# Moving three operand tiles of an attention and mixture-of-experts kernel to other SBUF addresses

## What was changed

Tiles are put in another order; nothing else is touched. A tile's size is counted per partition. `to_row_512` is 32 bytes and lies ahead of xT_w, which moves 32 bytes up. `before`, `gate_32` and `bias_b` (256, 128 and 64 bytes) come ahead of w3T_even, w3T_odd and uT_w, which move 448 bytes up. By the declared sizes, with each tile taking a multiple of 32 bytes, xT_w lay 32 bytes short of a multiple of 512 from the first large tile (w12), and uT_w and w3T 64 bytes past one; now all of them lie at a multiple, as w12, w_fold, ew, uT_hi and uT_lo did already. The first large tile itself begins 128 bytes past a multiple of 512. "The grid" stands below for these places. The small tiles between shift with them.

```diff
             x_out = sb("x_out", [P, DM], F32, early)
+            sb("to_row_512", [P, 8], F32, early)
             with ExitStack() as startup:
...
         row_out = sb("row_out", [P, 2, ROW])
+        before = sb("before", [P, P], BF16)
+        gate_32 = sb("gate_32", [P, 32])
+        bias_b = sb("bias_b", [P, 2, E])
 
         with ExitStack() as startup:
             raw = sb("raw", [P, RAW, CH], F32, startup)
...
         unread = sb("unread", [P, DM], BF16)
-        gate_32 = sb("gate_32", [P, 32])
         gate_sb = sb("gate_sb", [P, KD, E])
...
         ident = sb("ident", [P, P])
-        before = sb("before", [P, P], BF16)
         ones = sb("ones", [P, P], BF16)
...
         token_no = sb("token_no", [P, TILES])
-        bias_b = sb("bias_b", [P, 2, E])
         bias_t = sb("bias_t", [P, TILES, E])
```

## What the kernel has to compute

```python
scores = np.where(keep, scale * np.matmul(q, k.transpose(0, 1, 3, 2)), -1e9)   # B=4 H=8 S=768 D=64
a = softmax(scores)
x = np.matmul(a, v)                      # reshaped to 3072 x 512
x = ((x @ w1) * (x @ w2)) @ w3 @ w_out   # 512 -> 1024 -> 1024 -> 512
logits = x @ w_gate + modality_bias[modality_id]
e_idx = np.argmax(logits, axis=1)
for e in range(8):
    mask = e_idx == e
    h = np.maximum(x[mask] @ ew1[e], 0.0)
    out[mask] = gate_w[mask, None] * (h @ ew2[e])
```

## Where the time went without the edit

| what | value |
|---|---|
| time, median of 3 | 878.01 us (877.99 to 878.91) |
| the profiled execution | 878.74 us, span 877.1 us |
| TensorE busy (matmul) | 854.4 us, 97%, 7372 matmuls |
| TensorE busy (weight load) | 770.6 us, 88% |
| VectorE / ScalarE / GpSimd busy | 660.2 / 448.8 / 363.2 us |
| granted TensorE clock | 9 tenths or more in all 40 slices, mean 0.999 |
| 300 to 550 us: TensorE / VectorE / GpSimd busy | 246.67 / 195.51 / 159.08 us of 250 |
| chain that ended last | PE 57%; DVE 18%; issue 8%; POOL 7%; ACT 6% |

### One profiled run, no edit

The page is one execution under the profiler, slowest core; times in us unless marked ns, Lnnn a source line. Parts: engine busy times, 40 slices in busy tenths (PEclk is TensorE's granted clock), DMA queues, the critical chain, the costliest instruction groups (busy, mean ns, idle before and its releaser), DMA issues.

```text
span 877.1 us, 21594 instructions
## 1 busy us (share of the span) xinstructions
PE 854.4 (97%) x7372; PEld 770.6 (88%) x7372; DVE 660.2 (75%) x1428; ACT 448.8 (51%) x1135; POOL 363.2 (41%) x433
## 2 busy tenths in 40 slices
PE   7999999999999999999999999999999999999996
PEld 6788998988998988998988988989899999999994
DVE  6777777886887887888887884447877777777774
ACT  3455445645645736645636635343355555555555
POOL 2451237657647757648658657321100000000001
PEclk9999999999999999999999999999999999999999
DMA  8644723234234224234224222062471113511111
GB/s 234 200 141 161 253 85 116 91 94 132 62 99 128 89 99 131 62 106 121 85 94 127 65 94 86 13 228 61 146 241 48 48 48 96 191 48 48 48 49 37
DMA packets 100935, 94.38 MB, mean 108 GB/s; under 512 B 52078, under 2 KB 75120, under 8 KB 100848
## 3 DMA queue, kind: packets, MB, share of 16 engines
q1 hardware_dynamic: 95648, 79.33, 30.3%
q0 software_dynamic: 4192, 13.66, 4.2%
q10 hardware_dynamic: 1008, 0.27, 0.1%
HBM read 67.73 MB, written 25.58 MB: 106 GB/s over the span
## 4 chain that ended last, share of the span: by engine, by line
PE 57%; DVE 18%; issue 8%; POOL 7%; ACT 6%; SPq 2%; DMA 2%; POOLq 0%; DVEq 0%; ACTq 0%
ACT scores L1567 4%; PE misc L369 3%; PE misc L370 3%; PE misc L368 3%; PE acc_a L374 3%; PE acc_a L376 3%; PE acc_a L375 3%; PE acc_b L374 3%; PE acc_b L376 3%; PE acc_b L375 3%; POOL padding L994 2%; PE attn L368 2%; POOL product_a L994 2%; PE attn L370 2%; PE attn L369 2%
## 5 line engine op out<-in xcount | busy, mean ns | idle before, releaser
L1066 POOL DMA_INDIRECT out<-row_out,ids_i x24 | 25.4, 1058 | 221.0 <-DVE row_out L2301 209.4
L942 POOL TENSOR_TENSOR scores<-scores,row_inv 128x256 f32<-128x256 f32 x96 | 65.1, 699 | 112.2 <-DVE row_inv L2121 112.2
L1541 ACT ACTIVATE ew<-raw_e 128x1024 fp32r (+1 forms) x92 | 93.3, 1051 | 12.4 <-issue 10.8
L374 PE MATMUL acc_a<-xT_w,w 128*128 128x384 f32 x256 | 88.4, 345 | 1.6 <-issue 1.3
L374 PE MATMUL acc_b<-xT_w,w 128*128 128x384 f32 x256 | 88.1, 344 | 0.7 <-DVE ab L2173 0.4
L376 PE MATMUL acc_a<-xT_w,w 128*128 128x384 f32 x256 | 86.2, 337 | 0.0
L376 PE MATMUL acc_b<-xT_w,w 128*128 128x384 f32 x256 | 86.2, 337 | 0.0
L375 PE MATMUL acc_b<-xT_w,w 128*128 128x384 f32 x256 | 86.2, 337 | 0.0
L375 PE MATMUL acc_a<-xT_w,w 128*128 128x384 f32 x256 | 86.2, 337 | 0.0
L1567 ACT ACTIVATE scores<-scores,neg_max 128x132 f32<-128x132 f32 x192 | 75.1, 393 | 15.2 <-DVE neg_max L2111 15.2
L1541 ACT ACTIVATE uT_w<-ab 128x384 fp32r<-128x384 f32 x64 | 33.2, 519 | 84.7 <-DVE ab L2173 84.7
(11 more groups left out here) (407 smaller groups left out, 2960.1 us busy)
## 6 DMA issues: line engine op xcount, KB each, us to landing
raw_e<-in_moe_w SPq DMA_DIRECT2D x24, 512.0 KB, 8.1
raw<-in_moe_w SPq DMA_DIRECT2D x16, 512.0 KB, 5.7
gate_rows<-gate_T SPq DMA_DIRECT2D x30, 256.0 KB, 4.3
v_nat<-in_v SPq DMA_DIRECT2D x24, 256.0 KB, 3.2
x_mid<-x_out SPq DMA_DIRECT2D x24, 256.0 KB, 2.1
x_in<-x_mid SPq DMA_DIRECT2D x24, 256.0 KB, 2.6
x_in<-routed SPq DMA_DIRECT2D x96, 64.0 KB, 1.9
q_nat<-in_q SPq DMA_DIRECT2D x80, 64.0 KB, 2.2
```

The lines of the kernel that those rows point to most:

```text
L374: pe.matmul(o, w_hi, x_hi, start=start, stop=False, skip_group_check=True)
L942: pool.tensor_tensor(p, p, row_inv[:, at].unsqueeze(2).broadcast_to([P, 4, HALF]), ALU.mult).then_inc(probs_normal, 1)
L1541: return act.activation(o, i, ACT.Copy)
```

## On the chip

The edit hardly moved the run time (+0.18%).

The changed kernel took 879.98 us (median of 16 runs, 878.49 to 882.36), the kernel before in the same rounds 878.72 us (877.61 to 879.83). The ratio is 1.0018 with a 95% interval of 1.0010 to 1.0026: slower by 0.18%, where 1.4% less had been forecast. The profiled execution after took 879.66 us.

What follows compares the result with a forecast made beforehand. TensorE was taken to bound the kernel, busy 854.4 of 877.1 us. Savings of 4.9, 7 and 3.5 us made 15 us on TensorE; 80% counted, 12 us, so 878.0 - 12 = 866 us, range 858 to 876.

Steps and rivals of the forecast that it cites:

- Step 1: 512-column products with w_fold (576) and w3T (192): on the grid each saves 6.4 ns, together 4.9 us on TensorE.
- Step 2: 384-column products with xT_w (1536): their rate per column is equally slow, so each saves 4.5 ns, together 7 us.
- Step 3: 256-column products with uT_w as moving operand (1152): each saves some 3 ns on the grid, together 3.5 us.
- Step 4: Whole run: 80% of TensorE's 15 us, 12 us, shortens it; the rest partly becomes waits for VectorE in the middle stage.
- The way named as strongest to the other side: Pace belongs to the stage, not the address, and moved small tiles cost a little: 878 to 880 us; within 0.2%: 0.12.

## Looking back

### Why the prediction was wrong

The prediction: 866 us (858 to 876), faster with a chance of 0.82. Measured: 879.98 us, 0.18% slower (interval 0.10% to 0.26%).

**The main cause.** The change puts weights and moving operand of every large product at the same place past a multiple of 512, 128 bytes. At that place this is good for products of 512 columns and bad for those of 256. In the expert part the 256-column matmuls went from 117.8 to 120.0 ns, and some 140 of them, which had run at 113.3 ns, went to 120.0 too. That is 3.0 us over the 1131 distances between them, and the expert part, where TensorE sets the time, grew by 2.2 us. Two kernels show it. In the changed kernel, with only the experts' rows in uT_w (the moving operand of these products) put back to 64 bytes beyond the weights' place, from the second unit of rows on, the time fell by 0.31%, to 877.80 us against 879.08 for the kernel before. In the kernel before, with only these rows moved to the weights' place, it rose by 0.28%, to 881.44. The gains of the change were 0.8 us of pace in the fold part (1.3 us with the waits of that trace), and 0.3 us in the last w_fold product; the 2.4 us that the w_fold products saved in the main groups came back as 2.5 us of waits.

**Step 1, right: the 512-column products get faster.** The prediction read 226.4 ns of the one family with both operands alike against 232.9 ns of the others and took the difference to be the address. The w_fold product went to 226.7 ns after its first matmuls, and a small kernel in which TensorE alone runs such products shows 226.7 and 233.3 ns for the same two pairs of places, with all other engines idle. The sum was somewhat too large: 4.9 us forecast, 3.5 us measured (0.8 with w3T, 2.7 with w_fold), as a product needs some matmuls to reach the fast pace (231.7 ns in six steps of one read from the timeline, then 226.7) and the distances across other work gain nothing.

**Step 2, wrong: the slow rate of the other sizes as the same cost.** The prediction divided: 175 ns over 384 columns is 0.456 ns a column, as slow as 232.9 over 512, and so 4.5 ns were to be had from each, 7 us. But a matmul costs its columns and something on top that does not grow with them. With both operands at place 128 and the clock at its full 2.4 GHz (granted 1.00), TensorE alone takes 226.7, 173.5 and 119.9 ns for 512, 384 and 256 columns; less the columns at that clock (213.3, 160.0 and 106.7) that leaves 13.4, 13.5 and 13.2 ns. So 174 ns was the pace of a well placed 384-column matmul already. xT_w moved alone left the kernel at 878.95 us against 879.08 (ratio 0.9998, 0.9989 to 1.0007). A division by the columns is fair only between equal shapes; taking 512/2.4 from 226.4 and adding 160 would have given 173 ns, against a median of 174 ns between the starts in the kernel before: next to nothing to gain. The Trainium skill's "TensorE: Matmul & The Clock Gate", section "Back-to-back issue gap", has this form, columns over 2.4 GHz and a fixed part, with about 2.5 ns of fixed part for an isolated matmul; the form holds here while both operands have the same place, and the fixed part in these streams, with new weights for every matmul, is 13 ns; with the weights at 192 and the moving operand at 128 it is 20 ns at 512 columns (233.1) and 11 at 256 (117.8).

**Step 3, wrong in sign: the 256-column products were to save 3 ns each, 3.5 us.** They lost 2.6 ns each in the mean. The step took "off the grid" for a property of one tile, while what counts is the pair. TensorE alone at 256 columns: same place 119.9 ns, moving operand 64 further 117.8 ns, other pairs down to 113.3 ns. The mean duration of 279 ns before the change gave a warning. 279 - 162 = 117 ns less 106.7 ns leaves 10 ns on top of the columns, less than the 13 ns of the fast 512-column family. By this measure they were placed better than the family that served as the model. Nor was their pace one number: the trace of the kernel before has 113.3 ns for some 140 of them and 117.8 for the others, with both operands at the same places throughout. Why is open; a kernel with the same places and 21 matmuls fewer elsewhere had none at 113.3 ns, and its 256-column products took 0.6 us longer in all than those of the kernel before, so a part of that size of the 3.0 us is not settled by the places.

**Step 4, wrong: 80% of what TensorE saves shortens the run.** In the main groups, the long middle stage, almost nothing did. TensorE is busy 485.2 of 490.8 us there, which looks like a limit. Yet with 21 matmuls (4.9 us) left out of the w_fold products of that stage, and all tiles in their old places, the stage stayed at 490.9 us and the kernel gained 1.2 us (0.4 to 2.0). The start of the product that waits for VectorE's sink_probsT came 2.6 us later in sum, measured from the matmul before it; in the changed kernel 1.1 us. Waits for VectorE are thus about half of what takes the time back in these two. With the experts' rows put back, where the w_fold products saved as much, it was 0.5 of 2.0 us. The rest was not traced to one wait: modelled matmul ends hide part of every short wait, and the stage itself varied by 1.2 us between two traces with the same code in it.

**The way named as strongest to the other side** had the time right (878 to 880 us) by luck, as its mechanism is wrong. The pace does not belong to the stage, as TensorE alone shows. The moved small tiles are not the loss: with them moved and only the experts' rows put back the kernel was faster than before (877.80 us). VectorE's subtraction into uT_w, 830 ns before and 850 after, took 849 ns there.

### What to carry to other kernels

Before a pace is called slow, take the columns at the granted clock away and compare what is left, among equal shapes; a rate per column makes short matmuls look worse than they are. The place of an operand is judged against the place of the other operand and for the number of columns, not against a grid: try pairs in a small kernel with TensorE alone (it showed the paces of both kernels, 226.7, 233.3, 173.5, 117.8 and 120.0 ns, though not the 113.3 ns that one pair also had), let each pair run in before it is read, and place each use of a tile by its own view where a tile serves two shapes. And an engine that is busy 99% of a stage need not set its length; leaving out a few of its instructions there tells what a saving would be worth.

### What the runs showed of the hardware

- The distance between fp32r matmuls with new weights each depends on the places of the two operands past a multiple of 512 bytes, taken together, by up to 7.7 ns (226.6 to 234.3) at 512 columns and 6.9 ns (113.3 to 120.2) at 256, with nothing else running. The Trainium skill's "TensorE: Matmul & The Clock Gate", section "Step-by-step: what each phase is for", describes two independent read ports, so that loading the next weights takes no bandwidth from the running matmul. On that picture alone the place of the weights would make no difference to the stream; here it slows down or speeds up with that place (233.1 ns at 192, 226.7 at 128, moving operand at 128). What conflicts inside was not shown.
- Weights at places 256 apart gave the same rows of the table within 0.1 ns (128 and 384). A pair that is good for 512 columns need not be so for 256: 128 and 128 is the best at one and among the worst at the other.
- The pace needs some matmuls to settle after the operands change: up to ten distances of 224 to 236 ns before a steady 226.7. And it is not fixed by the places alone: with weights at 128 and moving at 192 the kernel before ran 256 columns at 113.3 ns in one stretch and at 117.8 in all others.
- A mean duration can fall by 2 ns (337 to 335, xT_w) while the starts keep their distance and the kernel its time.
- VectorE's subtractions differ from trace to trace without a tile moved: into uT_w 830 and 850 ns, into xT_w 998 and 971, in the kernel before and in the one with 21 matmuls less, all tiles in the same places. The changed kernel's 850 and 968 ns are thus no effect of its addresses that these runs show.
